# Moving the first full step's visits among the MLP blocks of an attention-and-two-MLPs kernel

## What was changed

Step 1 has 15 visits: level 0 of both halves, levels 1 to 5, the turns of k (two), k times v (two), y and the turn of y of the first half, and those of the second. Level 2 moves from slot 4 to 5, level 4 from 11 to 12, level 5 from 13 to 14, the turns of k from 14 and 15 to 16 and 17, the first k times v from 16 to 18, and the first results from 21 to 20. The second k times v stays at 19, the turns of y at 22 and 25, the second results at 24.

```diff
-    AT_SECOND = (-8, -6, 0, 4, 8, 11, 13, 14, 15, 16, 19, 21, 22, 24, 25)
+    AT_SECOND = (-8, -6, 0, 5, 8, 12, 14, 16, 17, 18, 19, 20, 22, 24, 25)
```

## The program it belongs to

```python
for t in range(S):
    cur = einsum('bhd,bhe->bhde', u[None] * kt, vt)
    y[:, :, t] = einsum('bhd,bhde->bhe', rt, state + cur)
    state = wt[:, :, :, None] * state + einsum('bhd,bhe->bhde', kt, vt)
x = y.transpose(0, 2, 1, 3).reshape(B * S, H * D)
h = x @ w_in;   x = (max(h, 0) + alpha * min(h, 0)) @ w_out
h = x @ w2_in;  x = (h * clip(h + 3, 0, 6) / 6) @ w2_out
```

## The kernel as it stood

| what | value |
|---|---|
| median of 3 runs | 941.15 us (941.14 to 942.0) |
| the profiled execution, its own time | 939.7 us |
| its span | 937.8 us |
| TensorE (PE) busy | 918.3 us, 98% |
| VectorE (DVE) busy | 616.4 us, 66% |
| ScalarE (ACT) busy | 299.4 us, 32% |
| TensorE idle between 80 and 142 us, waits of 0.2 us and more | 0.9, 0.8 (two), 0.7 (two), 0.3, 0.2 us |

### Profiler output for the unedited kernel

How to read it: one execution, slowest core, us unless ns; L and a number is a source line. 1 busy time by engine, 2 the same in 40 slices (tenths; PEclk the granted TensorE clock), 3 DMA queues, 4 the chain that set the end, 5 groups by cost and what they waited for, 6 DMA issues and landing times.

```text
span 937.8 us, 22727 instructions
## 1 busy us (share of the span) xinstructions
PE 918.3 (98%) x10150; PEld 767.6 (82%) x10150; DVE 616.4 (66%) x927; ACT 299.4 (32%) x564; POOL 49.4 (5%) x38
## 2 busy tenths in 40 slices
PE   6989999999999999999999999999999999999998
PEld 4889888888888878888888888888888888888887
DVE  6878989878878977786456975444445445445443
ACT  5765433433243233316332322122212212211211
POOL 0000000000000000000027730000000000000000
PEclk8999999999999999999999999999999999999999
DMA  6793053046026303500243220010010100000000
GB/s 195 232 233 88 14 177 103 3 132 198 28 77 179 102 3 122 169 34 3 69 150 100 88 101 1 1 67 1 26 43 1 67 1 1 34 1 0 35 1 35
DMA packets 30578, 68.29 MB, mean 73 GB/s; under 512 B 3376, under 2 KB 13232, under 8 KB 30480
## 3 DMA queue, kind: packets, MB, share of 16 engines
q1 hardware_dynamic: 30480, 66.84, 23.1%
HBM read 54.24 MB, written 12.58 MB: 71 GB/s over the span
## 4 chain that ended last, share of the span: by engine, by line
PE 57%; DVE 0%; issue 0%; DVEq 0%
PE banks L1273 27%; PE banks L1257 27%; PE banks L1130 1%; PE banks L1180 0%; PE banks L1291 0%; PE banks L1157 0%; PE banks L1143 0%; DVE A L909 0%; DVE y2T L1020 0%; DVE y2T L1023 0%; DVEq L323 0%; DVE own L903 0%
## 5 line engine op out<-in xcount | busy, mean ns | idle before, releaser
L1273 PE MATMUL banks<-gh,wsp 128*128 128x512 f32 (+1 forms) x1236 | 393.6, 376 | 0.4 <-DVE gl L988 0.2
L1273 PEld LDWEIGHTS banks<-gh,wsp 128*128 128x128 f32 x1236 | 228.1, 188 | 42.6 <-DVE y2T L1020 0.6
L1273 PE MATMUL banks<-gl,wsp 128*128 128x512 f32 (+1 forms) x618 | 230.5, 373 | 0.9 <-issue 0.9
L993 DVE SCALAR_TENSOR_TENSOR pos<-pos,banks 128x512 f32<-128x512 f32 x96 | 66.0, 688 | 174.9 <-ACT pos L690 174.9
L690 ACT ACTIVATE pos<-banks,three 128x512 f32<-128x512 f32 x96 | 66.3, 690 | 286.8 <-PE banks L1257 286.8
L1257 PE MATMUL banks<-xh_even,wsp 128*128 128x512 f32 (+1 forms) x672 | 153.1, 363 | 0.7 <-ACT xh_even L642 0.5
L1257 PE MATMUL banks<-xh_odd,wsp 128*128 128x512 f32 x576 | 147.6, 392 | 0.0
L1273 PEld LDWEIGHTS banks<-gl,wsp 128*128 128x128 f32 x618 | 116.4, 188 | 20.8 <-issue 1.1
L1257 PEld LDWEIGHTS banks<-xh_even,wsp 128*128 128x128 f32 x672 | 114.3, 188 | 20.8 <-ACT xh_even L642 1.1
L1257 PEld LDWEIGHTS banks<-xh_odd,wsp 128*128 128x128 f32 x576 | 107.1, 188 | 22.2
L977 DVE SCALAR_TENSOR_TENSOR pos<-neg,minus_slopes,pos 128x512 f32<-128x512 f32 (+1 forms) x112 | 78.5, 701 | 59.8 <-ACT pos L681 59.8
(11 more groups left out here) (99 smaller groups left out, 642.8 us busy)
## 6 DMA issues: line engine op xcount, KB each, us to landing
stage<-in_w_dram SPq DMA_DIRECT2D x32, 384.0 KB, 3.7
W<-in_w_dram SPq DMA_DIRECT2D x12, 448.0 KB, 3.6
K<-in_k_dram SPq DMA_DIRECT2D x12, 448.0 KB, 3.7
R<-in_r_dram SPq DMA_DIRECT2D x12, 448.0 KB, 6.7
V<-in_v_dram SPq DMA_DIRECT2D x12, 384.0 KB, 3.2
xin<-x_dram SPq DMA_DIRECT2D x6, 768.0 KB, 4.7
rt<-in_rt_dram SPq DMA_DIRECT2D x8, 384.0 KB, 4.3
KU<-in_kt_dram SPq DMA_DIRECT2D x8, 384.0 KB, 3.5
```

Of the source, the lines that this page charges most:

```text
L993: nc.vector.scalar_tensor_tensor(out=pos[:, j], in0=pos[:, j], scalar=6.0, in1=psum[i % HR], op0=ALU.min, op1=ALU.mult).then_inc(g_ready, 1)
L1273: last = nc.tensor.matmul(psum[YBANK + window][:, 0:n], w_[a][:, window * 128:(window + 1) * 128], g_[b], start=(f == 0 and j == 0), stop= ...
```

## Measured

About level: a run takes 0.27% more time than it did.

The changed kernel takes 942.92 us (median of 12 runs) where the kernel before took 941.1 us (12 runs): the ratio is 1.0027, with a 95% interval of 1.0016 to 1.0038. It is slower by a little, and clear of noise. The two medians by themselves give 1.0019, which lies inside that interval. The profiled execution of the changed kernel had a time of 941.62 us and a span of 939.7 us, 1.9 us over the 937.8 us of before.

The account below looks back on a forecast made before the run. The matrix engine, busy 98% of the span, was taken as the bound, so only its idle time could move. Gains of 1.3 us against costs of 3.2 us made some 1.8 us more: 942.9 us, range 941.3 to 944.5.

Parts of the forecast that it names:

- my sum: Step 1's visits: gains of 1.3 us less and costs of 3.2 us more, net some 1.8 us more, with nothing giving it back.
- my chances: Whole kernel: faster by over 0.2% 0.07, within 0.2% 0.50, slower by over 0.2% 0.43.
- The pause before the second k times v: TensorE before that visit: the first state update comes behind one more activation, with one block to cover; about 2.0 us more.
- The pause before the first results: TensorE before that visit: waits for the 2.3 us state update with one block to cover, 2.3 + 0.1 - 1.2, about 1.2 us.
- The gains: TensorE's waits before the turn of k (0.90 us) and first turn of y (0.39 us) are hidden: 1.3 us less.
- The costs: New waits for state updates before the second k times v (about 2.0 us) and first results (about 1.2): 3.2 us more.
- My case for the other side: VectorE reaches the update without the extra activation; earlier levels 4, 5 and both turns of y take 2.5 us idle: 940.2 us.
- Levels 2 and 3: Give nothing: level 2 loses its wait, but level 3 still starts when VectorE frees its banks, at 101.3 us.

## Looking back

### Why the prediction was right, and what was off in it

**The direction and the size were right.** I forecast 942.9 us, from 941.15, and the changed kernel measured 942.92 us against 941.1. That the two agree to 0.02 us is luck: single executions of the changed kernel ran from 940.75 to 945.46 us, and the stretch that my sum is about grew by 1.31 us, not by 1.8. Of my chances the largest, 0.50, stood on a change within 0.2%; the ratio is 1.0027, and its interval (1.0016 to 1.0038) begins just under that bound. The main cause of the loss is this: the change leaves one block of MLP matmuls (1.08 us) between the first and second k times v and one between the second and the first results, where before there were three and two. Each of these visits needs the pair of PSUM banks that VectorE empties by a state update of 2.3 us. TensorE now pauses 1.91 us before the second k times v and 1.19 us before the first results, and before the change the profile showed no pause of 0.2 us or more there. With those late moves alone, and the levels and turns of k where they were, the kernel took 943.03 us (1.0015 of before, 1.0003 to 1.0027), and the stretch around the visits, from the scores of level 1 to the first MLP block 512 columns wide, was 1.48 us longer than the 51.37 us of before; in the changed kernel it was 52.68 us, 1.31 us longer. With all visits in their changed places, but with VectorE taking the first update ahead of its activation and with most of the decay left out, so that an update took 1.6 us, the two pauses fell to 0.5 us, the stretch was 0.15 us shorter than before and the kernel took 941.15 us beside 940.42 (ratio 1.0006, 0.999 to 1.0023).

**The pause before the second k times v: right in size and parts.** I gave it 2.0 us, made of the missing blocks and of one activation that VectorE does ahead of the update since the visit moved a tile on. It was 1.91 us. With the update put ahead of the activation it was 1.19 us and the kernel took 941.49 us instead of 942.92. The 0.72 us between the two pauses are the activation's.

**The pause before the first results: its size was right, but it doesn't act alone.** I gave it 1.2 us, and it was 1.19. I priced a block at 1.2 us, from two blocks in the 2.45 us between the end of the second k times v and the results, and took it that nothing waited there before. A block alone is 1.08 us, and the results began 0.38 us after the matmul ahead of them, where the second results, which waited for nothing, begin 0.21 us after theirs; so some 0.17 us of the 2.45 was already a wait for the update. After the change that distance is 1.47 us, so the first results wait 1.26 us. That is near the 1.2 us that I gave, but only 1.08 us more than before. With the first results put back a slot, and all else changed, the pause was gone, the kernel took 942.45 us, and the stretch was 52.67 us against 52.68: the results start 3.39 us after the second k times v in either case, held by the update, and waits of 0.41 and 0.5 us stood before the visits behind them. Most of the 0.5 us goes with a wait of 0.40 us by VectorE for a load that took 5.7 us instead of 4.5 in that trace, so how much of the pause moves by the order of visits alone stays open.

**The gains were mis-sized.** I summed 0.90 us before the turn of k and 0.39 us before the turn of y, 1.3 us, from the idle times in the rows. With blocks counted the stretch up to the turn of k and the one behind the first results came out 1.07 and 0.68 us shorter, 1.75 together (0.09 us of it is a shorter pause inside the first results). For the turn of k the rows show why: before, the last matmul ahead of it began at 113.06 us and the turn at 114.24, 1.18 us later, and the next visit without a pause begins 0.12 us after such a matmul (115.93 and 116.05 in the changed kernel). The bracket counts from the modelled end of the last matmul, 0.28 us after its start, so a pause really costs about 0.16 us more than it says. The costs came to 1.98 + 1.08, close to the 3.2 us that I had. Together the stretch grew by 1.31 us and not by 1.8. My case for the other side, 2.5 us of idle time taken by levels 4 and 5 and both turns of y, doesn't come out of the rows: level 5 and both turns of y waited 1.1 us together and the turn of k 0.9, and the waits of 0.28 us before level 5 and 0.41 us before the second turn of y are still there after the change.

**Levels 2 and 3: right.** The wait of 0.43 us before level 2 went, and level 3's grew from 0.22 to 0.75 us. Level 3 still starts when VectorE has masked level 2, 13.65 us after level 1 before and 13.67 us after the change.

**The early moves are a gain that was swallowed.** The kernel with the late moves alone had a stretch of 52.85 us and the full change 52.68: hiding the pause at the turn of k brought TensorE to the first k times v 1.04 us earlier, but only 0.17 us was saved in the end. 0.72 us went since TensorE reached that visit earlier than VectorE was free for its update, and 0.17 us into a pause inside the first results. With all visits moved and the first update ahead of VectorE's activation, 0.84 us came through (52.85 to 52.01).

**What stays open.** The stretch explains 1.3 us. The medians differ by 1.8 us and the interval of the ratio stands for 1.5 to 3.6 us (0.0016 and 0.0038 of 941.1). In the profiled executions the stretch began anywhere from 87.6 to 90.6 us, and TensorE's order up to there is the same in all seven kernels, so I take what is over for the scatter of the program's start. The traces show one thing that goes with it: the granted clock over the first 84 us was 0.96 before, where the stretch began at 87.63 us; 0.94 in the changed kernel and in those with the late moves alone and with the update first (88.35, 89.46 and 88.00 us); and 0.90 in the other three (89.41, 90.63 and 89.63 us). TensorE was at the lower of its two levels, 1.2 GHz instead of 2.4, for a longer part of its start there. In the stretch itself it was 1.00 in all seven. No run shows why the share differs, or that it makes up the whole of the rest.

The Trainium skill, in "Perfetto Trace Analysis" under "Optimization Strategy", advises finding the gaps of the limiting engine and the instruction whose semaphore ends each. That led to the right updates here. But a gap that is closed is not always time won: with the first results put back, a gap of 1.19 us went and the stretch changed by 0.01 us, as a block moved into the gap and left its own place to new waits.

### What to carry to other kernels

When small visits share one buffer and are threaded through a stream of blocks, the space behind each visit has to cover what empties the buffer, here 2.3 us against blocks of 1.08 us; taking blocks from behind one visit to hide a shorter wait at another loses. Also see where the visit falls in the emptying engine's own order, since a tile further on can put other work ahead of it. To price a schedule from a trace, compare the distance between starts with the number of blocks in between, and don't add up the pauses.

### What the hardware showed that I had not expected

Inside the state part of the first results, which is 64 matmuls, TensorE can pause, and the profile names no releaser ("issue"). In the two kernels where it has a row of its own it stands behind the 17th matmul. The pause was 0.83 us with the update shortened and 0.57 us with the update also taken first, though the visit itself had not been edited (undisturbed, its 64 matmuls take 1.32 us). Without a row of their own, traces of it are in the kernel before (1.58 us for the same 64 matmuls) in the changed one (1.49 us) and in that with the update first (1.42 us), and none in the runs where TensorE came there latest after level 1 (the late visits alone, and the first results put back: 1.32 us). So a part of what is won by arriving earlier may be lost there, though the pause didn't simply grow with earliness: it was the shorter of the two in the kernel that came there earliest. The traces' DMA packets point to the supply of instructions. In all seven kernels one transfer of 16 KB on the queue that the profile calls "instruction" ended in this time, though the traces don't say for which engine. The table has its end, the start of the last matmul ahead of the place where TensorE pauses, and the start of the next one, all in us:

| kernel | transfer ended | last matmul ahead | next matmul |
|---|---|---|---|
| late visits alone | 128.68 | 130.42 | 130.43 |
| first results put back | 129.80 | 131.20 | 131.20 |
| update ahead of the activation | 126.73 | 128.10 | 128.20 |
| changed | 127.75 | 129.06 | 129.23 |
| before | 125.97 | 127.21 | 127.47 |
| update shortened | 128.19 | 128.80 | 129.85 |
| update shortened and first | 127.72 | 128.24 | 129.03 |

Where TensorE came to this place 1.40 us or more after the transfer's end it did not pause; in the other five it came 0.5 to 1.37 us after it, and went on 1.3 to 1.7 us after it. The place is fixed in the order of instructions: it is behind the 17th matmul where the results stand in slot 20 and behind the 8th in the kernel before, where one more block of nine matmuls stands ahead of them (for the kernel with the results put back, which doesn't pause, the same place is taken). All this fits instructions that come too late. No run moved the transfer by itself, and so this cause is not shown.

The vector operation of 384 elements per partition took 0.56 us and the same one of 48 elements 0.20 us. Worked out from these two, some 0.15 us doesn't shrink with the size. The Trainium skill, in "VectorE: DVE Perf Modes" under "The TRN2 errata", says that such operations pay a fixed cost per instruction, and by that rule, too, the shortened update saves less than its elements: the trace agrees.
